# A block's split moved ahead, a wait taken in two halves, and the order of work changed in the first couples of tiles

### What is the reference?

```python
def _attn_ref(q, k, v, p):
    ...
    p_packed = sm_attn(p, k, v)
    out = sm_attn(q, p_packed, p_packed)

def _moe_ref(x, w_in, w_out, a, b):
    h = x @ w_in
    h2 = h * h
    h3 = h2 * h
    P = a[0] + a[1] * h + a[2] * h2 + a[3] * h3
    Q = 1.0 + np.abs(b[0]) * np.abs(h) + np.abs(b[1]) * h2
    g = P / (Q + 1e-06)
    return (g @ w_out).astype(np.float32)

def _moe2_ref(x, w_in, w_out, g_ln):
    h = x @ w_in
    h_max = np.max(h, axis=-1, keepdims=True)
    e = np.exp(h - h_max)
    sm = e / (np.sum(e, axis=-1, keepdims=True) + 1e-09)
    solu = h * sm
    mu = np.mean(solu, axis=-1, keepdims=True)
    var = np.mean((solu - mu) ** 2, axis=-1, keepdims=True)
    ln = (solu - mu) / np.sqrt(var + 1e-06) * g_ln
    return (ln @ w_out).astype(np.float32)
```

### What does the change do?

The fourth W' block's high part is formed by ScalarE at the end of the attention queue and its low part by VectorE there too, instead of both behind step 4. The first output products wait for the last W' copy in two halves, each ahead of the two y banks that it shares. On VectorE U2 comes ahead of the inverse of the sums in the couples. In the third couple, TensorE forms the first output tile behind product 2 instead of ahead of product 5.

```diff
--- before.py
+++ after.py
@@ -632,6 +632,7 @@
         early["head"](act, 3)
         job_to_sbuf(act, f, 1)
         early["reciprocal"](act, 2)
+        early["block_hi"](act, 3)
 
     def vector(dve, next_coefficients, early):
         dve.memset(packT2[:, :, :], 0.0).then_inc(zeros, 1)
@@ -753,6 +754,7 @@
         early["low"](dve, 1)
         early["high"](dve, 2)
         early["back"](dve, 2)
+        early["block_lo"](dve, 3)
 
     def gpsimd(pool, step, den_ready):
 
@@ -885,8 +887,6 @@
 
     def splits_at(s):
 
-        if s < FP:
-            return [(0, 3, 0), (0, 3, 1)] if s == EARLY else []
         u = s - FP - 4
         bt, n = 1 + u // (2 * FP), u % (2 * FP)
         return [(bt, n // 2, n % 2)] if 0 <= u and n < FP and bt < BATCH else []
@@ -987,6 +987,8 @@
         q, f2 = s // FP, s % FP
         pe.wait_ge(g_lo_ready, s + 1)
         for n in range(KT):
+            if s == 0 and n % 2 == 0:
+                pe.wait_ge(attention["wp_act_out"], 2 * JOBS - 1 + n // 2)
             if f2 == 0 and n % 2 == 0:
                 wait_for(pe, y_out_act, 2 * (q - 1) + n // 2 + 1)
             cols = slice(n * P, (n + 1) * P)
@@ -1006,8 +1008,6 @@
                 next_h(pe)
             if s < LAG:
                 continue
-            if s == LAG:
-                pe.wait_ge(attention["wp_act_out"], 2 * JOBS)
             outputs(pe, s - LAG)
 
     def split_x_hi(act, q):
@@ -1618,7 +1618,7 @@
                 tile_h(pe, c, j, 1)
                 output(pe, c, j, 1, 2, every)
                 return
-            first, second = is_couple(c, j, 1), is_couple(c, j, 2)
+            first, second, third = (is_couple(c, j, n) for n in (1, 2, 3))
             if first:
                 turn(pe, c, j, 0, 1)
             wait_for(pe, c11_ready, u - 1)
@@ -1634,12 +1634,14 @@
                 pe.wait_ge(solu_ready, 2)
             elif second:
                 output(pe, c, j, 1, 2, front)
-            else:
+            elif not third:
                 output(pe, c, j, 0, 2, every)
             wait_for(pe, c12_ready, u - 1)
             product(pe, 5, bank_c, y_sums(j, 1), w_diffs(1), True)
             pe.wait_ge(p1_out, u)
             product(pe, 2, bank_a, y_block(t, 1), w_block(1, 0), False)
+            if third:
+                output(pe, c, j, 0, 2, every)
             pe.wait_ge(u2_ready, u)
             if first:
                 pe.wait_ge(w_diff_lo_ready, 3)
@@ -1935,9 +1937,9 @@
                 w_low(dve, 3)
                 return
             if is_couple(c, j, 1):
-                inverse(dve, c, j, 1)
                 dve.wait_ge(w_diff_ready, 4)
                 u2(dve, c, j)
+                inverse(dve, c, j, 1)
                 variance(dve, c, j, 1)
                 scaling(dve, c, j, 1)
                 u3_and_c22(dve, c, j)
```

### Where does the old version spend its time?

The page is one execution under the profiler, slowest core; times in us unless marked ns, Lnnn a source line. Parts: engine busy times, 40 slices in busy tenths (PEclk is TensorE's granted clock), DMA queues, the critical chain, the costliest instruction groups (busy, mean ns, idle before and its releaser), DMA issues.

```text
span 1163.7 us, 22820 instructions
## 1 busy us (share of the span) xinstructions
PE 1117.4 (96%) x8480; PEld 999.4 (86%) x8480; DVE 1006.0 (86%) x1634; ACT 877.2 (75%) x1370; POOL 448.3 (39%) x332
## 2 busy tenths in 40 slices
PE   5788889999999999999999999999999999999998
PEld 3455559999999999999999999998788888888887
DVE  6987889999999999999999999998767676776771
ACT  4677898888888888888888888866756666675673
POOL 3755543343343433433434334345524334343200
PEclk9989999999999999999999999999999999999999
DMA  9999963210212122112121121121453635445441
GB/s 340 375 357 405 352 238 104 85 40 29 86 49 76 33 64 86 39 46 69 50 76 50 47 86 40 57 74 57 145 177 127 193 118 180 144 149 170 130 157 46
DMA packets 94544, 149.69 MB, mean 129 GB/s; under 512 B 10992, under 2 KB 58096, under 8 KB 94448
## 3 DMA queue, kind: packets, MB, share of 16 engines
q1 hardware_dynamic: 94448, 148.41, 37.9%
HBM read 91.23 MB, written 57.15 MB: 128 GB/s over the span
## 4 chain that ended last, share of the span: by engine, by line
PE 87%; DVE 5%; ACT 3%; issue 2%; DMA 2%; POOL 0%; SPq 0%; DVEq 0%; ACTq 0%; POOLq 0%
PE ps_y L73 12%; PE ps_y L75 12%; PE ps_y L74 11%; PE ps_h L73 6%; PE ps_h L75 6%; PE ps_h L74 6%; PE ps_o L75 5%; PE ps_o L74 5%; PE ps_o L73 5%; PE ps_h L1562 4%; PE ps_h L1564 4%; PE ps_h L1563 4%; PE ps_turn L395 2%; PE ps_s L412 1%; PE ps_s L467 1%
## 5 line engine op out<-in xcount | busy, mean ns | idle before, releaser
L1088 POOL TENSOR_TENSOR den<-den,h_abs 128x576 f32<-128x576 f32 x128 | 224.2, 1752 | 380.8 <-ACT den L1041 380.8
L73 PE MATMUL ps_y<-g_hi,wout_hi 128*128 128x288 f32 x1024 | 303.2, 296 | 1.6 <-ACT wp_out L579 1.6
L74 PE MATMUL ps_y<-g_lo,wout_hi 128*128 128x288 f32 x1024 | 302.1, 295 | 0.0
L75 PE MATMUL ps_y<-g_hi,wout_lo 128*128 128x288 f32 x1024 | 301.1, 294 | 0.0
L73 PEld LDWEIGHTS ps_y<-g_hi,wout_hi 128*128 128x128 f32 x1024 | 191.8, 187 | 1.9 <-ACT wp_out L579 1.9
L75 PEld LDWEIGHTS ps_y<-g_hi,wout_lo 128*128 128x128 f32 x1024 | 192.9, 188 | 0.0
L74 PEld LDWEIGHTS ps_y<-g_lo,wout_hi 128*128 128x128 f32 x1024 | 192.1, 188 | 0.0
L73 PE MATMUL ps_h<-x_hi,wp_hi 128*128 128x288 f32 x512 | 152.7, 298 | 1.2 <-DVE wp_lo L1103 1.1
L74 PE MATMUL ps_h<-x_lo,wp_hi 128*128 128x288 f32 x512 | 151.4, 296 | 0.0
L75 PE MATMUL ps_h<-x_hi,wp_lo 128*128 128x288 f32 x512 | 150.8, 295 | 0.0
L1035 ACT ACTIVATE h_abs<-ps_h 128x576 f32<-128x576 f32 x128 | 83.3, 651 | 82.8 <-PE ps_h L75 82.6
(11 more groups left out here) (174 smaller groups left out, 2490.0 us busy)
## 6 DMA issues: line engine op xcount, KB each, us to landing
wp_scratch<-wp_out SPq DMA_DIRECT2D x32, 512.0 KB, 6.9
wp_lo<-wp_scratch SPq DMA_DIRECT2D x32, 512.0 KB, 4.2
c_scratch<-terms SPq DMA_DIRECT2D x32, 512.0 KB, 2.8
c_raw<-c_scratch SPq DMA_DIRECT2D x32, 512.0 KB, 4.4
k_main<-in_k SPq DMA_DIRECT2D x16, 576.0 KB, 8.7
q_main<-in_q SPq DMA_DIRECT2D x16, 576.0 KB, 8.2
v_main<-in_v SPq DMA_DIRECT2D x16, 576.0 KB, 7.8
y_scratch<-y_out SPq DMA_DIRECT2D x16, 576.0 KB, 3.3
```

Of the source, the lines that this page charges most:

```text
L73: pe.matmul(out, lh, rh, start=first, stop=False)
L74: pe.matmul(out, lh, rl, start=False, stop=False)
L75: return pe.matmul(out, ll, rh, start=False, stop=last)
L1088: pool.tensor_tensor(den[s % 3][:, :, :], den[s % 3][:, :, :], h_abs[:, :, :], ALU.mult)\
```

### How long did it take before?

| | |
|---|---|
| time, median of 3 | 1163.09 us (1162.2 to 1166.01) |
| profiled execution, its time | 1165.48 us |
| its span | 1163.7 us |
| TensorE busy | 1117.4 us, 96% |
| VectorE busy | 1006.0 us, 86% |
| ScalarE busy | 877.2 us, 75% |
| GpSimd busy | 448.3 us, 39% |
| mean granted TensorE clock | 0.993 |

### What did the forecast say?

The prediction took TensorE, busy for 96% of the span, to bound the kernel. Its terms summed as -2.4 - 0.6 + 4.5 = +1.5 us, giving 1164.6 us, range 1161.0 to 1168.0.

### Did it help?

New time over old: 1.0215, so slower.

| | before | after |
|---|---|---|
| time, median | 1163.09 us | 1188.62 us |
| profiled execution: its time, its span | 1165.48, 1163.7 us | 1197.18, 1195.4 us |
| TensorE busy | 1117.4 us, 96% | 1125.4 us, 94% |
| VectorE busy | 1006.0 us, 86% | 1049.6 us, 88% |
| chain that ended last, TensorE / VectorE | 87% / 5% | 34% / 41% |

The change made the kernel slower: ratio 1.0215, 95% interval 1.0184 to 1.0247, about 25 us. That it is slower is clear of the noise; whether by more than 2% is not. VectorE is busy 43.6 us longer with the same 1634 instructions, and it now holds the largest share of the chain.

A forecast was written before the change was run, and what follows sets the result against it.

The forecast's parts named there:

- 2.4 us gained at the start: Start of the output products: TensorE's waits of 1.6 us (last W' copy) and 1.1 us (fourth block's split) go; 2.4 of 2.7 kept.
- 0.6 us gained by U2 ahead of the inverse: First couple: U2 ahead of the inverse should remove TensorE's 0.6 us of waits for h_sum.
- 4.5 us lost in the third couple: Third couple, output tile behind product 2: TensorE idles 6.2 us for the first product's copy in place of 1.7 us.
- VectorE's work as only reordered: Start of the output products: VectorE has no free time and is only reordered, so low parts 2 and 3 arrive later.
- the gain could be given back: Where the couples begin: VectorE, the busier engine there, comes no earlier, so the early 2.4 us are lost: 1167.2 us.

### Why was the prediction wrong?

The prediction said 1164.6 us, no change that counts, as the sum of three terms: 2.4 us gained at the start, 0.6 us gained by U2 ahead of the inverse, 4.5 us lost in the third couple. The kernel took 1188.62 us.

**The main cause.** In the couples, U2 (a VectorE addition of 128x512 elements, 0.69 us, whose sum TensorE waits for) was put ahead of the inverse (three small VectorE instructions that turn the sums of exponentials into factors). The prediction priced this at 0.6 us gained; alone it made the kernel slower by about 19 us (1182.26 us beside 1163.13 us, ratio 1.016). The failing step was to price a move within one queue by the waits that it removes, with instruction durations taken as fixed. The waits for U2's sum did go away (they were 0.46 us in the first couple and 0.18 us in the third, not 0.6 us in the first). But the inverse has two instructions on 128x2 elements, the guard addition and the square, that take 0.16 us each. Before, they ended 0.3 us ahead of GpSimd's 2.4 us subtraction y_sum_lo; behind U2 one or both begin inside it and last until it ends, up to 2.36 us. The transposes and U3, the next such sum (h_sum), come late, and TensorE, which waited for nothing in the later couples before, waits for U3: 14.1 us in 11 waits after, 16.3 us in 14 with this part alone. With U2 ahead and the inverse moved further back, behind the transposes, the small instructions come as GpSimd ends, and the time is that of the kernel before (1162.48 us, ratio 0.9994). With the same move made in the whole change, the ratio 1.0215 becomes 1.0053 (1170.51 us beside 1165.1 us). So neither the lateness of the inverse nor U2's place costs anything measurable; what costs is where the small instructions fall.

The 160 ns of these instructions told of no risk. The trace before did, in its first couple, where the guard addition took 0.70 us and ended with a GpSimd instruction (801.16 beside 801.14):

```profile
800.46 0.70 DVE L1849 TENSOR_SCALAR stats<-stats 128x2 f32<-128x2 f32 x1
...
799.42 1.72 POOL L1817 TENSOR_TENSOR y_sum<-y_sum,y_lo 128x256 f32<-128x256 f32 x1
```

And the fourth W' block's two subtractions together took 2.50 us, from 181.33 us on, beside GpSimd's product of 181.81 us, where others took 0.68 us each. The prediction used neither.

The Trainium skill, SBUF — State Buffer, "Who interferes with whom", says that a VectorE instruction with two SBUF inputs contends with a GpSimd instruction that reads SBUF, that one in a two-port mode (tensor_scalar can enter one) contends with GpSimd too, and that the loser is blocked for the winner's whole instruction. The trace agrees: the guard addition (a tensor_scalar) and the square of the inverse (two SBUF inputs) were held until GpSimd's end to within 0.03 us, while U3, which has one input in PSUM, kept its 0.69 us inside a GpSimd subtraction (before, from 963.21 us, GpSimd's from 963.04 us for 2.00 us).

**The start.** The fourth W' block's earlier split and the wait for the last W' copy in two halves were to gain 2.4 us. Both waits that the prediction wanted gone are gone, and TensorE was busy 2.8 us longer by 184 us. But the gain was not kept: the two early parts alone measured 1165.27 us, ratio 1.0025 (1.0003 to 1.0047). The prediction took VectorE's work as only reordered. With the early parts, GpSimd's product for the denominator starts at another point of VectorE's queue, and single VectorE instructions with two SBUF inputs take 1.9 to 2.0 us in place of 0.75. They do so with the split moved alone, too; what shifts the two queues against each other is read from the rows and not tested further. VectorE is 99% busy there, so it falls behind, ScalarE's copy of y follows, and TensorE waits up to 2.6 us at a time for the banks. The prediction warned that the gain could be given back, but where the couples begin, and it came at 210 us; the 1167.2 us that it gave for that case is 1167.0 by its own terms.

**The third couple.** The wait was foreseen: with the output tile behind product 2, TensorE waits for the first product's copy, 6.2 us forecast, 5.85 us in the trace after and 5.8 us with this part alone, in place of 1.7 us for c_lo (the low part of the block that the output tile reads). Its price was put too small: 4.5 us forecast, 5.5 us in the profiled execution of this part alone (1169.2 us of span beside 1163.7 us) and 7 to 22 us by the interval of the timed ones (1173.96 us, ratio 1.0124). Part of what was left out is the clock: the granted clock was 0.54 in the 6 us stretch in which TensorE resumed work, 0.64 and then 0.79 with this part alone, against 1.00 before. At a mean of 0.54 most of that stretch was at 1.2 GHz in place of 2.4 GHz, so its 5.21 busy us did the work of about 2.8 us, 2.4 us lost (13 matmuls there, and 28 in 6 us where the clock was full). The Trainium skill, TensorE: Matmul & The Clock Gate, "What's actually happening", says that an idle engine falls to that lower level, and the trace agrees. What makes the rest of the interval was not found; the one profile doesn't show it, and the kernel with the whole change but the inverse out of GpSimd's way speaks for its lower end: there this stall and the early parts together cost 3 to 9 us.

**The sum.** Of the 25 us measured, about 19 go away when the inverse is moved out of GpSimd's way, and the other two parts keep 6 us. Added up from the parts timed alone it fits less well: about 19 us of the inverse, 2 to 3 us of the early parts and 5.5 us of the third couple by its profile make about 27 us, but with the third couple's median, 10.8 us over before, they make about 32 us. So the parts either overlap or the third couple's median, of four executions, is too high; no run here decides that.

### What carries over to other kernels?

Before an instruction is moved on VectorE, look at what GpSimd does at its new place: one with two SBUF inputs, or a tensor_scalar like the guard addition here, can cost what is left of GpSimd's instruction on top of its own time, however small it is (0.16 us became 2.36 us). Look in the trace for groups of one shape with two durations (0.16 and 0.70 us in the inverse before the change): where the long ones lie beside a GpSimd instruction, they mark such places. And before a block of TensorE work is moved behind a wait, ask what that block had been hiding: here 24 matmuls had covered a wait of 6 us.

### What was not expected of the hardware?

A two-element instruction took 2.36 us, 15 times its 0.16 us, with nothing in the list of waits for it, because the profile counts the blocked time as busy. VectorE's busy time rose by 43.6 us without one instruction more. And the distance between harmless and costly was small: done 0.3 us ahead of GpSimd's instruction the inverse was free, and with 0.69 us of other work put in front of it, it cost the kernel about 19 us. The order of the start matters too: a VectorE subtraction that began 0.34 us ahead of GpSimd's product kept its 0.75 us, and it was GpSimd's that took 1.72 us in place of 1.44 us.
